# Attention and gated MLP in one kernel: v loaded in quarters by channel and turned by VectorE, with every second channel of k stationary

## The diff under test

v is loaded by four DMAs a tile. DMA number q brings channels 64q to 64q+63 of all the tile's tokens to partitions 32q to 32q+31; a token's piece is 64 channels, 256 bytes. A partition holds every 32nd token. VectorE then transposes 32 x 32 blocks: it reads every second channel (h = 0 or 1) of a block of 32 tokens, and writes out_t, which serves as the buffer for turned v (`vt_f = out_t`), two instructions of 128 x 512 a tile. After it partition p of half h holds channel 2p+h. Therefore k is made stationary in the same order: `every_h` takes every second channel of k, in `raw_scores`, in `scores1` and in `norms` (for the k half). The 128 columns of a stationary operand of k lie 8 bytes apart instead of 4.

`turn_v` leaves TensorE. On VectorE it stands at f = 3 of a step, after unit 3 and after the split of k, and in the prologue between `fold_squares(0)` and `vt(0)`. `vt` on ScalarE and VectorE reads SBUF instead of PSUM. The waits that TensorE had ahead of `turn_v` at f = 5 now stand at f = 6 ahead of `attend`. In the prologue the first chunk of batch 1's raw scores runs ahead of the wait for the constants. Tokens of a chunk are now 128 consecutive ones, so the output rows of a store are runs of 1 KB in memory instead of 4 KB.

```diff
-    vv = v.rearrange("b (p j) c -> b p j c", p=P)
-    ov = out.rearrange("(b p j) c -> b p j c", b=B, p=P)
+    vv = v.rearrange("b (m l) (i d) -> i b l m d", l=BL, d=C // QUADS)
+    ov = out.rearrange("(b j p) c -> b p j c", b=B, p=P)
...
+        def every_h(ap, h):
+            return ap.rearrange("p (k h) -> p h k", h=H)[:, h, :]
...
         def v_tile(eng, b, tile, n, slot):
-            eng.dma_start(v_in[:, slot, 0:n * C].rearrange("p (j c) -> p j c", c=C),
-                          vv[b, :, bass.ds(TC * tile, n), :]).then_inc(v_loaded[slot], 16)
+            for q in range(QUADS):
+                eng.dma_start(v_in[q * BL:(q + 1) * BL, slot, 0:n * C].rearrange("l (m d) -> l m d", m=n * QUADS),
+                              vv[q, b, :, bass.ds(TC * QUADS * tile, n * QUADS), :]).then_inc(v_loaded[slot], 16)
...
-                                                raw[:, r, 1, j * C + c * P:j * C + (c + 1) * P],
+                                                every_h(raw[:, r, 1, j * C:(j + 1) * C], c),
...
-            def turn_v(x, slot, loads, n, banks=ps_aux):
-
-                pe.wait_ge(v_loaded[slot], 16 * loads)
-                for h in range(H):
-                    for j in range(n):
-                        last = nc.tensor.transpose(banks[h][:, j * P:(j + 1) * P],
-                                                   v_in[:, slot, j * C + h * P:j * C + (h + 1) * P], ident[:, :])
-                last.then_inc(v_turned, 1)
...
-            pe.wait_ge(consts, 2)
-            turn_v(0, 0, 1, TC, banks=ps_val)
-
-            raw_scores(ps_out, TILES // RING, 0, 1, done=False, first=True)
+
+            raw_scores(ps_out, TILES // RING, 0, 1, done=False, first=True)
+            pe.wait_ge(consts, 2)
             norms(0, ps_gate[0])
...
+            def turn_v(x, slot, loads, n):
+                dve.wait_ge(v_loaded[slot], LOAD * loads)
+                for h in range(H):
+                    last = nc.vector.transpose(
+                        vt_f[:, h, 0:n * P].rearrange("p (m l) -> p m l", l=BL),
+                        v_in[:, slot, 0:n * C].rearrange("p (m l h) -> p h m l", h=H, l=BL)[:, h, :, :])
+                last.then_inc(v_turned, 1)
...
             fold_squares(0)
-            vt(0, TC, banks=ps_val)
+            turn_v(0, 0, 1, TC)
+            vt(0, TC)
...
                     if nx:
+                        if f == 3:
+                            turn_v(t + 1, 1 - odd, i + odd + 1, nx)
                         if f == 5:
                             vt(t + 1, nx)
```

More of the change, by code:

```diff
@@ L53, in attention_gated_mlp @@
     NEWTON = 12
+    BL = 32
+    QUADS = P // BL
+    LOAD = 16 * QUADS
     assert H == 2 and TILES == 12 and GV_PIECES == 6 and WO_PIECES == 3 and B == 2 and AHEAD == 4
@@ L103, in attention_gated_mlp @@
         out_t = sb("out_t", [P, H, TC * P])
+        vt_f = out_t
         stage = sb("stage", [P, 2, GW])
@@ L321, in step @@
                     if not last:
-                        value(vv[b, :, bass.ds(TC * (t + 1 - TILES * b), nx), :].offset * 4)
+                        for q in range(QUADS):
+                            value(vv[q, b, :, bass.ds(TC * QUADS * (t + 1 - TILES * b), nx * QUADS), :].offset * 4)
                     sp.wait_ge(v_turned, turned)
@@ L394, in scores1 @@
                     for j in range(n):
-                        ks = slice(j * C + c * P, j * C + (c + 1) * P)
                         qs = slice(j * C, (j + 1) * C)
-                        last = product(ps_aux[0][:, c * C:(c + 1) * C], [(qk_hi[:, 1, ks], qk_lo[:, 1, ks])],
+                        last = product(ps_aux[0][:, c * C:(c + 1) * C],
+                                       [(every_h(qk_hi[:, 1, qs], c), every_h(qk_lo[:, 1, qs], c))],
                                        [(qk_hi[:, 0, qs], qk_lo[:, 0, qs])], j == 0, j == n - 1)
@@ L406, in norms @@
                         i = 2 * w + h
-                        nc.tensor.matmul(ps[:, i:i + 1], fold2[:, w, h * P:(h + 1) * P], ones[:, 0:1],
+                        part = every_h(fold2[:, w, :], h) if w else fold2[:, w, h * P:(h + 1) * P]
+                        nc.tensor.matmul(ps[:, i:i + 1], part, ones[:, 0:1],
                                          start=True, stop=True)
@@ L488, in _ @@
             for c in range(H):
-                nc.tensor.matmul(ps_aux[c][:, 0:C], raw[:, 0, 1, c * P:(c + 1) * P], raw[:, 0, 0, 0:C],
+                nc.tensor.matmul(ps_aux[c][:, 0:C], every_h(raw[:, 0, 1, 0:C], c), raw[:, 0, 0, 0:C],
                                  start=True, stop=False)
@@ L536, in step @@
                             spread(1, ps_aux[1])
-                    if nx and f == 5:
+                    if nx and f == 6:
                         if soft == 1:
@@ L547, in step @@
                         pe.wait_ge(staged_dve, t + 1)
-                        turn_v(t + 1, 1 - odd, i + odd + 1, nx)
-                    if nx and f == 6:
                         turns = isinstance(t, int) and t == TILES - 1
@@ L608, in attention_hi, with vt @@
                 last.then_inc(a_hi_done, 1)
-            def vt(x, n, banks=ps_aux):
+            def vt(x, n):
                 act.wait_ge(v_turned, x + 1)
                 for h in range(H):
-                    last = nc.scalar.activation(vt_hi[:, h, 0:n * P], banks[h][:, 0:n * P], ACT.Copy)
+                    last = nc.scalar.activation(vt_hi[:, h, 0:n * P], vt_f[:, h, 0:n * P], ACT.Copy)
                 last.then_inc(vt_hi_done, 1)
@@ L852, in attention_lo, with vt @@
                 last.then_inc(a_done, 1)
-            def vt(x, n, banks=ps_aux):
+            def turn_v(x, slot, loads, n):
[5 more added lines that the diff above has]
+                last.then_inc(v_turned, 1)
+            def vt(x, n):
                 dve.wait_ge(vt_hi_done, x + 1)
                 for h in range(H):
-                    last = nc.vector.tensor_tensor(vt_lo[:, h, 0:n * P], banks[h][:, 0:n * P],
+                    last = nc.vector.tensor_tensor(vt_lo[:, h, 0:n * P], vt_f[:, h, 0:n * P],
                                                    fl(vt_hi[:, h, 0:n * P]), ALU.subtract)
```

## The program it belongs to

```python
qn = q / (np.linalg.norm(q, axis=1, keepdims=True) + 1e-06)
kn = k / (np.linalg.norm(k, axis=1, keepdims=True) + 1e-06)
s = kn.transpose(0, 2, 1) @ qn / tau          # 256 x 256 per batch
a = softmax(s, axis=-1)
x = v @ a                                     # 6016 x 256 per batch
# then, for all 12032 rows of x:
xn = x / rms(x) * rms_g
out = (silu(xn @ w_gate) * (xn @ w_val)) @ w_out     # d_ff = 1536
```

## The kernel as it stood

| | |
|---|---|
| median of three runs | 1391.71 us |
| span of the profiled execution, first to last instruction | 1388.8 us |
| TensorE busy with matmuls | 1372.5 us, 99% of the span |
| VectorE busy | 646.8 us, 47% |
| ScalarE busy | 557.7 us, 40% |
| DMA moved | 54.50 MB, mean 39 GB/s over the span |
| DMA moved in the first two fortieths of the span | 298 and 277 GB/s |

### Profiler output for the unedited kernel

The page is one execution under the profiler, slowest core; times in us unless marked ns, Lnnn a source line. Parts: engine busy times, 40 slices in busy tenths (PEclk is TensorE's granted clock), DMA queues, the critical chain, the costliest instruction groups (busy, mean ns, idle before and its releaser), DMA issues.

```text
span 1388.8 us, 18598 instructions
## 1 busy us (share of the span) xinstructions
PE 1372.5 (99%) x6780; PEld 1169.4 (84%) x6780; DVE 646.8 (47%) x1197; ACT 557.7 (40%) x1056; POOL 0.8 (0%) x7
## 2 busy tenths in 40 slices
PE   8999999999999999999999999999999999999998
PEld 7878888888888888888899888888888888888888
DVE  4865454454544544454444434434434344344343
ACT  5654444344443443334343333333333333333332
POOL 0000000000000000000000000000000000000000
PEclk9999999999999999999999999999999999999999
DMA  8730110101101000000000000000000000000000
GB/s 298 277 121 1 62 60 0 60 0 60 60 0 60 0 30 30 1 31 27 1 31 28 1 31 31 0 30 0 30 30 0 30 30 0 30 30 0 27 16 12
DMA packets 19335, 54.50 MB, mean 39 GB/s; under 512 B 2146, under 2 KB 7010, under 8 KB 19298
## 3 DMA queue, kind: packets, MB, share of 16 engines
q1 hardware_dynamic: 19298, 54.01, 11.2%
HBM read 41.68 MB, written 12.32 MB: 39 GB/s over the span
## 4 chain that ended last, share of the span: by engine, by line
PE 96%; DVE 1%; DMA 1%; ACT 1%; issue 0%; SPq 0%; DVEq 0%; ACTq 0%
PE ps_gate L373 28%; PE ps_val L373 28%; PE ps_out L373 27%; PE ps_aux L373 7%; PE ps_aux L382 2%; PE ps_aux L482 1%; PE ps_aux L426 1%; PE ps_aux L449 1%; DMA raw<-in_k_dram 1%; PE ps_out L382 0%; DVE sqr_acc L771 0%; DVE wgv_lo L913 0%; ACT sqr L577 0%; DVE hid L890 0%; ACT hid_hi L651 0%
## 5 line engine op out<-in xcount | busy, mean ns | idle before, releaser
L890 DVE TENSOR_TENSOR hid<-ps_val,sg 128x512 f32<-128x512 f32 (+1 forms) x288 | 195.8, 680 | 424.4 <-PE ps_val L373 420.5
L651 ACT ACTIVATE hid_hi<-hid 128x512 fp32r<-128x512 f32 (+1 forms) x288 | 179.5, 623 | 445.8 <-DVE hid L890 445.8
L895 DVE TENSOR_TENSOR hid_lo<-hid,hid_hi 128x512 fp32r<-128x512 f32 (+1 forms) x288 | 196.2, 681 | 201.6 <-ACT hid_hi L651 201.6
L647 ACT ACTIVATE sg<-ps_gate 128x512 f32<-128x512 f32 (+1 forms) x288 | 170.1, 591 | 249.5 <-PE ps_gate L373 248.4
L373 PE MATMUL ps_gate<-xt_hi,wgv_hi 128*128 128x512 f32 (+1 forms) x576 | 226.4, 393 | 1.7 <-DVE xt_lo L879 1.7
L373 PE MATMUL ps_out<-hid_hi,wo_hi 128*128 128x512 f32 (+1 forms) x576 | 223.8, 389 | 1.2 <-DVE hid_lo L895 1.2
L373 PE MATMUL ps_gate<-xt_lo,wgv_hi 128*128 128x512 f32 (+1 forms) x576 | 222.0, 385 | 0.0
L373 PE MATMUL ps_gate<-xt_hi,wgv_lo 128*128 128x512 f32 (+1 forms) x576 | 222.0, 385 | 0.0
L373 PE MATMUL ps_out<-hid_hi,wo_lo 128*128 128x512 f32 (+1 forms) x576 | 221.9, 385 | 0.0
L373 PE MATMUL ps_val<-xt_hi,wgv_hi 128*128 128x512 f32 (+1 forms) x576 | 221.7, 385 | 0.0
L373 PE MATMUL ps_val<-xt_hi,wgv_lo 128*128 128x512 f32 (+1 forms) x576 | 221.7, 385 | 0.0
(11 more groups left out here) (107 smaller groups left out, 1123.2 us busy)
## 6 DMA issues: line engine op xcount, KB each, us to landing
v_in<-in_v_dram SPq DMA_DIRECT2D x22, 512.0 KB, 4.2
out_dram<-stage SPq DMA_DIRECT2D x22, 512.0 KB, 2.9
raw<-in_q_dram SPq DMA_DIRECT2D x21, 512.0 KB, 4.4
raw<-in_k_dram SPq DMA_DIRECT2D x21, 512.0 KB, 5.2
stage<-in_moe_w_out_dram SPq DMA_DIRECT2D x6, 256.0 KB, 2.9
raw<-in_q_dram SPq DMA_DIRECT2D x3, 384.0 KB, 5.0
raw<-in_k_dram SPq DMA_DIRECT2D x3, 384.0 KB, 6.0
xn<-in_moe_w_gate_dram SPq DMA_DIRECT2D x3, 256.0 KB, 5.1
```

Of the source, the lines that this page charges most:

```text
L647: nc.scalar.activation(sg[:, s, 0:n * P], ps_gate[s][:, 0:n * P], ACT.Silu).then_inc(silu_done, 1)
L651: nc.scalar.activation(hid_hi[:, s, 0:n * P], hid[:, s, 0:n * P], ACT.Copy)\
L890: nc.vector.tensor_tensor(hid[:, s, 0:n * P], ps_val[s][:, 0:n * P], sg[:, s, 0:n * P], ALU.mult)\
L895: nc.vector.tensor_tensor(hid_lo[:, s, 0:n * P], hid[:, s, 0:n * P], fl(hid_hi[:, s, 0:n * P]), ALU.subtract).then_inc(hid_split, 1)
```

## Measured

New time over old: 0.9882, so faster.

The changed kernel takes 1374.66 us (median of 1374.11, 1375.22, 1377.45 and 1369.72), the kernel before 1390.91 (median of four runs, the three above and 1390.11): a ratio of 0.9882, with a 95% interval of 0.9861 to 0.9902. So it is 1.2% faster, 16.3 us; the forecast was 1373.5 us, within 1370.0 to 1380.6. The profiled execution took 1374.11 us with a span of 1372.3, which is 1.8 us of surroundings where I had added 2.9.

A forecast was written before the change was run, and what follows sets the result against it. TensorE, busy 99% of the span, was taken as the bound. Turning removed -20.0, prologue +1.6, tail +0.2 sum to -18.2 us: span 1370.6, time 1373.5 us, range 1370.0 to 1380.6.

The forecast's parts named there:

- The turning's removal: TensorE in the steps: without v's transposes for tiles 1 to 23, 20.0 us come off, all on the chain.
- Two transposes at 0.67 us: VectorE at f = 3 of each step: 1.35 us the pair, covered by 4.2 us of room in step 0.
- v's transfer: DMA of v in the steps: 256-byte packets at 30 ns, v landing 7.6 us after first issue, cost 0.
- The straight line: Packet price on the DMA queue, drawn through 4 KB (161 ns) and 1 KB (50 ns): 22 ns for 256 bytes.
- The rival of a late v: VectorE's wait at f = 3: at 100 ns a packet, 108 us lost, time about 1480 us; chance 0.04.
- Every second channel stationary: TensorE's passes that load k, 248 f32 and 192 of scores1: strided load changes nothing, 0 us.
- The prologue: +1.6 us: Ahead of the first gate passes: VectorE's pair and whole vt before the norms make the softmax 1.6 us late.
- the 82 that I had named as a sign of being wrong: End of the prologue: forecast wrong if the first gate starts after 82 us; 78.9 was expected.
- the prologue costs more than 1.6 us: Rival: dear packets (+2.4), slow transposes (+3.0), second half clock (+1.7), together 1380.6 us; chance 0.16 of above 1377.
- The sync engine issues four DMAs of 0.34 us instead of one: 1.0 us more: Sync engine's queue at each v tile: three extra issues delay what follows by 1.0 us.
- Tile 0's turning ... its removal gives only an earlier wait: 0: TensorE in the prologue: norms' matmuls can't start before the fold ends at 51.54, so removal gains 0.
- the half clock could fall elsewhere or for longer: TensorE around the prologue's holes: same clock loss as before assumed; 1.7 us less or more possible.

The follow-up runs named there:

- after: The changed kernel itself, first set of runs, against the kernel before: 1374.66 us, ratio 0.9882.
- e1_again: The changed kernel run again with no edit: 1374.87 us, ratio 0.9883 to the kernel before.
- e11_k_contig: The changed kernel with k stationary in contiguous halves again instead of every second channel: 1373.63 us, ratio 0.9871 to the kernel before.
- e12_pair_twice: The changed kernel with VectorE's pair of transposes made twice in the steps, the second pair unread: 1376.65 us, ratio 0.9899 to the kernel before.

## Afterwards

### Why the prediction was right, and where its sum was not

**The turning's removal: -20.0 us.** Right: 20.27 with the tail in it, from distances between starts on TensorE's timeline. The busy time taken away is 19.7 us, which happens to be close; the timeline's number contains the refill and is the one to use. That the turning cost what the timeline says, and that the layout gave nothing, is shown by the turning put back.

**Two transposes at 0.67 us: 0 on the path.** Right in size (687 ns each, 676 as the mean with the shorter ones) and in effect (doubling them: 0.3 us in the steps). The 2.2 us each that I had kept as the upper end did not come.

**v's transfer.** The straight line through 4 KB and 1 KB packets gave 22 ns for 256 bytes, I took 30. Against the kernel with v as one DMA, whose page has 28258 packets and 11.9% of a span of 1367.4 us:

```profile
q1 hardware_dynamic: 28258, 54.01, 11.9%
```

the changed kernel's packets took 0.139 x 16 x 1372.3 - 0.119 x 16 x 1367.4 = 449 us more; with the 3072 packets of 4 KB that are gone (161 ns each, 494 us) that is 943 us for 48128 packets, some 20 ns each. The line was right. The Trainium skill, in DMA: Bandwidth & Descriptors, section Specifications, says that below 512 bytes the engine reads, modifies and writes. By my estimate in the rival that would have made 44 ns of it; this load, from memory into SBUF, shows nothing of that. In step 0 v was there 6.5 us after its first issue (94.15 to 100.68; I had 7.6), and VectorE waited 0.95 us for it (I had 2, and none in the later steps, where it waited twice more, 0.8 us together). The rival of a late v never came near.

**Every second channel stationary: 0.** Right, 4 ns a load. The Trainium skill, in Advanced Engine Details and Errata, section Memory Cachelines, asks for two hits on a line of 16 bytes; these loads, 195 ns for 191, agree. The loads of the transposes in the turning put back, 209 ns for 140, are slower with the same stride, so "free" holds for the matmuls measured and not for every use of TensorE.

**The prologue: +1.6 us.** This term was mis-sized: 3.77 in the profile compared here, 3.2 to 4.9 in the four profiles that leave the prologue's order alone (after, e1_again, e11_k_contig, e12_pair_twice). One of them, the changed kernel run again, has its first gate pass at 82.17, beyond the 82 that I had named as a sign of being wrong. It is one of the rivals, "the prologue costs more than 1.6 us", that partly came, and by two steps of the working that failed:

- "The sync engine issues four DMAs of 0.34 us instead of one: 1.0 us more". The four hold the queue for 3.5 to 4.7 us in this stretch, and for 1.9 to 2.9 in the steps. The price was read from DMAs of 128 descriptors; each of these four has 512, and in this stretch the DMA engines are full. What stands behind them goes out late: batch 1's first k by 5.0 us, its second by 3.7, its third by 2.3. I had looked at the second k only, and the first is the one that TensorE waits for.
- "Tile 0's turning ... its removal gives only an earlier wait: 0". It was not idle work in that place: it kept TensorE busy where it had nothing else. With it gone and k late there is a hole of 2.6 us, and the clock falls to 0.50 for most of the 24 passes behind it. I had written that the half clock could fall elsewhere or for longer, 1.7 us, and left it out of the sum.

The step that did give the +1.6, VectorE's pair and vt ahead of the norms, costs nothing in the changed kernel: in its profile and in those of all its reorderings q_diag is ready 1.1 to 4.3 us before TensorE comes to it. It shows only where v comes as one DMA, and there it is 1.1 us. Its terms as written add up to 55.25 and 2.2 us for the norms' copy, not to 55.4 and 2.4.

How the 3.77 us divide can be read from TensorE's timeline. The norms' matmuls start at 53.75 instead of 51.59, behind the four passes that waited for k: 2.16 us. From there to the spread it is 8.19 us instead of 6.58: 1.61, the slower passes. From the spread to the first gate pass it is 19.09 us in both. Of the 2.16 some 0.7 was there before v's first issue, and in this execution the fold of the squares, which ended at 53.50, would have held the norms nearly as long. With the hole filled the 1.6 are gone and the 2.0 stay (53.55). The profiles are single executions, and the norms' start varies from 53.20 to 54.12 over the four profiles above, so this is good to about half a microsecond. What of the late k is the issue and what the small packets is not told apart: with v's four loads ahead of k or behind it a hole stayed, with v as one DMA there were two short ones of 0.32 and 0.56 us.

So the time came within 1.2 us of the forecast in part by luck. The prologue took 2.2 us more than forecast, and the profiled execution lies 0.55 under the median; against that stand an allowance for the time around the span that was 1.1 too large and steps that gave 0.5 more (20.27 against 19.8). The fourth run of the kernel before also lowered its median by 0.8, so the gain is 16.3 us where I had forecast 18.2.

The spread between executions of one kernel goes with the clock too. Every execution has its mean granted clock on record. In the ten of the changed kernel it was 0.999 in the two fastest (1369.72 and 1370.09 us), 0.998 in the next two (1373.25, 1374.11), 0.996 in four (1374.50 to 1377.24) and 0.994 in the two slowest (1377.45, 1378.33). 0.005 of 1372 us is 6.9 us, of the 8.6 between fastest and slowest. With the hole filled it was 0.999 or 1.000 in all four. In the two profiled ones of the ten the clock was below 1.00 only between 50 and 75 us; where the others lost it wasn't seen.

### What to carry to other kernels

Work removed from the bounding engine in its steady state came off here one to one at the distance between starts, and that could be read in advance; what can't be read off so easily is the ramp, where the removed work may have filled a wait that now turns up bare, with a lower clock behind it. Splitting one load into four with small rows cost nothing in the steps but held the issuing queue for microseconds where the DMA engines were full: look at what stands behind it on the queue, and consider another form for the one tile that is loaded there. Where a hole in the ramp can't be closed, a few matmuls without use in it may cost nothing and keep the clock. And compare executions by their granted clock before explaining a difference of a few microseconds.

### What the runs showed of the hardware

- A DMA of 512 descriptors of 256 bytes was issued in 0.32 us at best and 2.85 us at worst; four of them in 1.92 to 2.85 us in the steps, 3.45 to 4.73 us in the saturated prologue, against 0.35 us there for the same bytes in 128 descriptors.
- A packet of 256 bytes took an engine about 20 ns (worked out above), against 161 ns for 4 KB.
- VectorE's transpose in blocks of 32 x 32, 128x512 f32, its input read with a stride of two: 687 ns, as much as an elementwise pass of that size (688).
- A weight load of 128x128 f32 with every second column: 195 ns for 191 ahead of a matmul, 209 for 140 ahead of a transpose.
- The granted clock stayed at 1.00 through 2.56 us in which TensorE did nothing but transposes of the identity, and through the passes behind them. Holes of 2.63 us, and once of 0.78 and 0.25, were followed by 0.50, one of 0.35 before the change and 0.32 and 0.56 with v as one DMA by 1.00. The length of the hole alone doesn't decide: ahead of the attend one of 2.43 us was followed by 0.50 (before the change), one of 2.71 by 1.00 (v as one DMA).
- The mean granted clock of an execution, 0.994 to 0.999, ordered the ten executions of the changed kernel by time, 1378.33 to 1369.72 us.
